# A step of a recurrence woven with two expert layers: seven portions of expert work in place of eight, A as the inverse's left factor, the first inverses by halves

**Profiler page.** How to read it: one execution, slowest core, us unless ns; L and a number is a source line. 1 busy time by engine, 2 the same in 40 slices (tenths; PEclk the granted TensorE clock), 3 DMA queues, 4 the chain that set the end, 5 groups by cost and what they waited for, 6 DMA issues and landing times.

```text
span 1177.4 us, 50439 instructions
## 1 busy us (share of the span) xinstructions
PE 1135.9 (96%) x22388; PEld 1069.0 (91%) x22388; DVE 548.1 (47%) x962; ACT 613.1 (52%) x1492; POOL 624.8 (53%) x703
## 2 busy tenths in 40 slices
PE   6779899999999999999999999999999999999999
PEld 6668899999999999998999999999999999999898
DVE  5666534634544544543553463463454454443120
ACT  2545565455456455455555546536645645545535
POOL 7544755357257247346356445635725734634747
PEclk7889999999999999999999999999999999999999
DMA  5434433134142233333332323313314233221322
GB/s 151 125 103 145 118 92 111 49 104 119 42 118 78 85 101 84 94 90 82 99 97 75 105 62 103 112 47 102 110 53 114 81 87 98 81 56 45 83 59 68
DMA packets 111063, 106.77 MB, mean 91 GB/s; under 512 B 51712, under 2 KB 93952, under 8 KB 110848
## 3 DMA queue, kind: packets, MB, share of 16 engines
q1 hardware_dynamic: 110848, 103.56, 31.0%
HBM read 95.65 MB, written 3.93 MB: 85 GB/s over the span
## 4 chain that ended last, share of the span: by engine, by line
PE 90%; DVE 4%; POOL 2%; ACT 1%; DMA 1%; issue 1%; SPq 0%; DVEq 0%; ACTq 0%; POOLq 0%
PE bank L623 35%; PE bank L491 20%; PE bank L671 15%; PE bank L650 6%; PE bank L508 3%; PE bank L515 3%; PE bank L569 2%; PE bank L531 2%; PE bank L597 2%; PE bank L521 2%; DVE t_b L874 2%; DMA room<-wo 1%; ACT x_b L701 0%; DVE room L939 0%; DMA room<-wi 0%
## 5 line engine op out<-in xcount | busy, mean ns | idle before, releaser
L478 POOL TENSOR_TENSOR wl<-room,wh 128x320 fp32r<-128x320 f32 x264 | 244.2, 928 | 49.4 <-ACT wh L701 46.2
L468 POOL TENSOR_TENSOR gl<-room,gh 128x256 fp32r<-128x256 f32 x192 | 146.4, 764 | 161.0 <-ACT room L800 160.3
L874 DVE TENSOR_TENSOR t_b<-bank,level 128x512 bf16<-128x512 f32 x120 | 82.5, 687 | 238.7 <-PE bank L491 236.5
L474 POOL TENSOR_TENSOR hl<-room,hh 128x256 fp32r<-128x256 f32 x72 | 62.0, 861 | 234.5 <-ACT hh L701 234.5
L701 ACT ACTIVATE wh<-room 128x320 fp32r<-128x320 f32 x264 | 123.9, 470 | 101.0 <-PE bank L671 47.3
L701 ACT ACTIVATE x_b<-bank 128x512 bf16<-128x512 f32 x120 | 71.7, 598 | 145.0 <-PE bank L491 144.2
L800 ACT ACTIVATE gh<-bank 128x256 fp32r<-128x256 f32 x192 | 73.7, 384 | 100.9 <-PE bank L623 100.2
L671 PE MATMUL bank<-wh,gh 128*128 128x320 f32 x384 | 121.9, 317 | 0.0
L623 PE MATMUL bank<-x_hi,w_hi 128*128 128x256 f32 x648 | 117.9, 290 | 1.6 <-DVE x_hi L930 1.4
L671 PE MATMUL bank<-wl,gh 128*128 128x320 f32 x384 | 118.3, 308 | 0.0
L671 PE MATMUL bank<-wh,gl 128*128 128x320 f32 x384 | 118.2, 308 | 0.0
(11 more groups left out here) (124 smaller groups left out, 2618.3 us busy)
## 6 DMA issues: line engine op xcount, KB each, us to landing
room<-wo SPq DMA_DIRECT2D x264, 160.0 KB, 2.2
st<-bk SPq DMA_DIRECT2D x24, 512.0 KB, 4.1
dec<-wdec SPq DMA_DIRECT2D x24, 260.0 KB, 3.9
ak<-a_in SPq DMA_DIRECT2D x48, 128.0 KB, 4.1
r<-rv_in SPq DMA_DIRECT2D x24, 256.0 KB, 2.5
v<-rv_in SPq DMA_DIRECT2D x24, 256.0 KB, 2.9
tv<-vt_in SPq DMA_DIRECT2D x48, 80.0 KB, 2.6
vu<-vt_in SPq DMA_DIRECT2D x48, 80.0 KB, 2.8
```

The source lines that it names most:

```text
L468: pool.tensor_tensor(gl[:, n % M2 % GT, :], gr[:, n % GR, :], gh[:, n % M2 % GT, :], ALU.subtract).then_inc(gl_ok, 1)
L474: pool.tensor_tensor(hl[:, m, :], h_t[:, (u * M1 + m) % HR, :], hh[:, m, :], ALU.subtract).then_inc(hl_ok, 1)
L478: pool.tensor_tensor(wl[:, n % WS, :], wr[:, n % WR, :], wh[:, n % WS, :], ALU.subtract).then_inc(wl_ok, 1)
L874: nc.vector.tensor_tensor(t_b[:, :, :], pt(P_T), wide(level_mask[x]), ALU.mult).then_inc(e_t, 1)
```

**Old kernel.**

- time, median of 3: 1179.68 us (1176.84 to 1180.12)
- profiled execution: 1179.59 us, span 1177.4 us
- TensorE busy: 1135.9 us, 96% of the span
- GpSimd, ScalarE, VectorE busy: 624.8, 613.1, 548.1 us
- chain that ended last: TensorE 90%, VectorE 4%, GpSimd 2%
- TensorE busy in 0 to 100 us: 73.3 us
- TensorE busy in 800 to 1100 us: 298.9 us of 300

**Reference program.**

```python
for t in range(S):                                   # S = 768, head_dim = 40
    y[:, :, t] = einsum('bhd,bhde->bhe', rt, state)
    Sa = einsum('bhde,bhe->bhd', state, at)
    state = state * wt[:, :, None, :] - einsum('bhd,bhe->bhde', Sa, bt)
    state = state + einsum('bhd,bhe->bhde', vt, kt)
x = y.transpose(0, 2, 1, 3).reshape(B * S, H * D)    # 3072 x 320
x = maximum(maximum(x @ w1, x @ w2), x @ w3) @ w_out # 320 -> 768 -> 320
h = x @ w_in                                         # 320 -> 2048
out = (h * tanh(log1p(exp(min(h, 20))))) @ w_out2    # 2048 -> 320 (h itself above 20)
```

**Patch.** Slot 14 loses its portion, so that the experts of a unit are dealt to 14 portions in place of 16: the middle product (`x2`) is one portion instead of two, and what follows has seven instead of eight. The left factor of the levels (`n_b`) is now A = I + N in place of N: at step 0 VectorE, later GpSimd, adds the identity before ScalarE copies, the mask of the first level keeps the diagonal, and so the first `g` starts its sums afresh and the seed is no longer summed into the second bank. The inverses of steps 0 to 2 are done in two halves of the heads with banks of their own. In units other than the last the second maximum of the chunks 2, 3 and 4 is issued on VectorE behind the next mask.

```diff
+EARLY = 3
-        SLOT = ("z P", "u", "P", "s", "sum ru", "P", "y", "decay S0 P O0", "s0", "S1 S2 P O1", "ak", "S3 P O2", "rv", "S4 P", "bt kt P", "")
+        SLOT = ("z P", "u", "P", "s", "sum ru", "P", "y", "decay S0 P O0", "s0", "S1 S2 P O1", "ak", "S3 P O2", "rv", "S4 P", "bt kt", "")
-        PORTIONS = parts([("h", m, j) for m in range(M1) for j in range(3)], 6) + parts([("x2", k, 0) for k in range(M1)], 2)
+        PORTIONS = parts([("h", m, j) for m in range(M1) for j in range(3)], 6) + [[("x2", k, 0) for k in range(M1)]]
+        def shares(g):
+            return (slice(0, NPP // 2), slice(NPP // 2, NPP)) if g < EARLY else (slice(0, NPP),)
+        SECOND = {P_T: 5, P_X: 6, P_XT: 7}
+        def of_share(bk, i):
+            return bk if i == 0 else SECOND[bk]
+        def through(n, per):
+            return n + min(n, EARLY * per)
+        def upto(per, n, g, i):
+            return through(n, per) + i + 1
+        BEHIND = (2, 3, 4)
...
 # GpSimd
+                    if n == LEVELS[0]:
+                        done(pool.tensor_tensor(m[:, :], m[:, :], eye_b[:, :], ALU.add))
-                if kind == "n":
-                    pool.wait_ge(n_ok, g + 1)
+                if kind == "n" and g > 0:
+                    pool.wait_ge(e_n, g + 1)
                     pool.tensor_tensor(nf[:, :, :], nf[:, :, :], wide(eye), ALU.add).then_inc(a_ok, 1)
...
 # TensorE
-                    tiles(P_X, xt_b, eyes(eye_b), start="first").then_inc(p_x, 1)
-                    tiles(P_XT, eyes(eye_b), xt_b, start="first")
+                    for i, pps in enumerate(shares(g)):
+                        tiles(of_share(P_X, i), xt_b, eyes(eye_b), start="first", pairs=pps).then_inc(p_x, 1)
                 if kind == "t":
                     pe.wait_ge(n_ok, g + 1)
-                    pe.wait_ge(e_x, NX * g + 1 + k)
-                    tiles(P_T, n_b, x_b).then_inc(p_t, 1)
+                    for i, pps in enumerate(shares(g)):
+                        pe.wait_ge(e_x, upto(NX, NX * g + k, g, i))
+                        tiles(of_share(P_T, i), n_b, x_b, pairs=pps).then_inc(p_t, 1)
                 if kind == "g":
+                    for i, pps in enumerate(shares(g)):
+                        pe.wait_ge(e_t, upto(NL, NL * g + k, g, i))
+                        pe.wait_ge(e_xt, upto(NL, NL * g + k - 1, g, i) if k else through(NL * g, NL))
+                        if k < NL - 1:
+                            tiles(of_share(P_X, i), xt_b, t_b, start="none" if k else "first", pairs=pps).then_inc(p_x, 1)
+                        tiles(of_share(P_XT, i), t_b, xt_b, start="none" if k else "first", pairs=pps).then_inc(p_xt, 1)
...
 # ScalarE
-                if kind == "n":
-                    act.wait_ge(e_n, g + 1)
+                if kind == "seed":
+                    for i, pps in enumerate(shares(g)):
+                        act.wait_ge(p_x, upto(NX, NX * g, g, i))
+                        copy(x_b[:, pps, :], pt(of_share(P_X, i))[:, pps, :]).then_inc(e_x, 1)
+                if kind == "seed":
+                    act.wait_ge(a_ok, g + 1)
                     copy(n_b[:, :, :], nf[:, :, :]).then_inc(n_ok, 1)
...
 # VectorE
+                    if g == 0:
+                        dve.wait_ge(e_n, 1)
+                        nc.vector.tensor_tensor(nf[:, :, :], nf[:, :, :], wide(eye), ALU.add).then_inc(a_ok, 1)
...
+                if kind == "t" and x in BEHIND and unit_of(g) is not None:
+                    maximum(unit_of(g), x, 2)
...
-                if kind == "h" and j > 0:
+                if kind == "h" and j > 0 and not (j == 2 and m in BEHIND and u < UNITS - 1):
+                    maximum(u, m, j)
```

More of the change, by code:

```diff
@@ L211, in unit_of @@
             return (g - 1) // 2 - 1 if g % 2 and g >= 3 else None
+        BEHIND = (2, 3, 4)
+        assert all(PREP[FILLED[m] + 1] == ("t", m) for m in BEHIND)
         def ends(g):
@@ L261, in schedule @@
             run("store", UNITS - 1, 0)
-        NC_FIRST, NC_ALL, NZERO = 11, 45, 2
+        NC_FIRST, NC_ALL, NZERO = 11, 46, 2
         @block.sync
@@ L483, in _, with tiles @@
         def _(pe):
-            def tiles(bk, lhs, rhs, n=C, start="each", passes_on=False):
+            def tiles(bk, lhs, rhs, n=C, start="each", passes_on=False, pairs=slice(0, NPP)):
                 o, final = pt(bk), None
-                for pp in range(NPP):
+                for pp in range(pairs.start, pairs.stop):
                     for rr in HALF:
-                        fresh = start == "each" or (start == "first" and pp == 0)
+                        fresh = start == "each" or (start == "first" and pp == pairs.start)
                         final = nc.tensor.matmul(o[rr, pp, 0:n], lhs[rr, pp, :], rhs[rr, pp, 0:n], start=fresh,
@@ L534, in prepare @@
                     pe.wait_ge(x0_ok, g + 1)
-                    pe.wait_ge(e_x, NX * g)
+                    pe.wait_ge(e_x, through(NX * g, NX))
                     pe.wait_ge(e_yt, g)
-                    tiles(P_X, xt_b, eyes(eye_b), start="first").then_inc(p_x, 1)
-                    tiles(P_XT, eyes(eye_b), xt_b, start="first")
+                    for i, pps in enumerate(shares(g)):
+                        tiles(of_share(P_X, i), xt_b, eyes(eye_b), start="first", pairs=pps).then_inc(p_x, 1)
                 if kind == "t":
                     pe.wait_ge(n_ok, g + 1)
-                    pe.wait_ge(e_x, NX * g + 1 + k)
-                    tiles(P_T, n_b, x_b).then_inc(p_t, 1)
+                    for i, pps in enumerate(shares(g)):
+                        pe.wait_ge(e_x, upto(NX, NX * g + k, g, i))
+                        tiles(of_share(P_T, i), n_b, x_b, pairs=pps).then_inc(p_t, 1)
                 if kind == "g":
[L544 to L548, removed]
+                    for i, pps in enumerate(shares(g)):
[4 more added lines that the diff above has]
+                        tiles(of_share(P_XT, i), t_b, xt_b, start="none" if k else "first", pairs=pps).then_inc(p_xt, 1)
                 if kind == "x0":
-                    pe.wait_ge(e_xt, NL * (g + 1))
-                    tiles(P_X, xt_b, eyes(eye_b), start="first").then_inc(p_x, 1)
+                    pe.wait_ge(e_xt, through(NL * (g + 1), NL))
+                    tiles(P_X, xt_b, eyes(eye_b), start="first").then_inc(p_x, len(shares(g)))
                 if kind == "r":
                     pe.wait_ge(a_ok, g + 1)
-                    pe.wait_ge(e_x, NX * g + NL + 1)
+                    pe.wait_ge(e_x, through(NX * g + NL + 1, NX))
                     tiles(P_T, nf, xf).then_inc(p_r, 1)
@@ L563, in prepare @@
                     tiles(P_X, xt_b, rl_b, start="none")
-                    tiles(P_X, yt_b, t_b, start="none").then_inc(p_x, 1)
+                    tiles(P_X, yt_b, t_b, start="none").then_inc(p_x, len(shares(g)))
                 if kind == "ak":
@@ L600, in chain @@
                     pe.wait_ge(e_z, g + 1)
-                    pe.wait_ge(e_x, NX * (g + 1))
+                    pe.wait_ge(e_x, through(NX * (g + 1), NX))
                     pe.wait_ge(e_bt, g + 1)
@@ L703, in run @@
             def run(kind, g, x):
-                if kind == "n":
-                    act.wait_ge(e_n, g + 1)
+                if kind == "seed":
[4 more added lines that the diff above has]
+                    act.wait_ge(a_ok, g + 1)
                     copy(n_b[:, :, :], nf[:, :, :]).then_inc(n_ok, 1)
-                if kind == "seed":
-                    act.wait_ge(p_x, NX * g + 1)
-                    copy(x_b[:, :, :], pt(P_X)).then_inc(e_x, 1)
                 if kind == "g":
                     if x < NL - 1:
[L712 to L715, removed]
+                        for i, pps in enumerate(shares(g)):
+                            act.wait_ge(p_x, upto(NX, NX * g + 1 + x, g, i))
+                            copy(x_b[:, pps, :], pt(of_share(P_X, i))[:, pps, :]).then_inc(e_x, 1)
+                    for i, pps in enumerate(shares(g)):
+                        act.wait_ge(p_xt, upto(NL, NL * g + x, g, i))
+                        copy(xt_b[:, pps, :], pt(of_share(P_XT, i))[:, pps, :]).then_inc(e_xt, 1)
                 if kind == "yt":
@@ L719, in run @@
                 if kind in ("x0", "c"):
-                    act.wait_ge(p_x, NX * g + NL + (1 if kind == "x0" else 2))
-                    copy(xf[:, :, :], pt(P_X)).then_inc(e_x, 1)
+                    act.wait_ge(p_x, through(NX * g + NL + (1 if kind == "x0" else 2), NX))
+                    copy(xf[:, :, :], pt(P_X)).then_inc(e_x, len(shares(g)))
                 if kind == "bt":
@@ L869, in run @@
                     nc.vector.tensor_tensor(nf[:, :, :], pt(P_T), wide(lower), ALU.mult).then_inc(e_n, 1)
+                    if g == 0:
+                        dve.wait_ge(e_n, 1)
+                        nc.vector.tensor_tensor(nf[:, :, :], nf[:, :, :], wide(eye), ALU.add).then_inc(a_ok, 1)
                 if kind == "t":
                     if g == 0:
```

(15 more changed lines are left out.)

**After the run.** The edit cost 6.2% of the run time.

The changed kernel takes 1252.01 us (median of 4, 1246.08 to 1256.68) where the kernel before takes 1178.96 us (median of 4 as well): a ratio of 1.0625, with a 95% interval of 1.0586 to 1.0664. The profiled execution took 1256.68 us, with a span of 1254.9 us. The seed product is gone (22004 matmuls in place of 22388), and yet TensorE is busy for longer, 1163.4 us in place of 1135.9 us, and idle for 91.5 us in place of 41.5 us.

A forecast was written before the change was run, and what follows sets the result against it. TensorE was taken as the bound from about 110 to 1130 us, so work removed and new waits count in full. 1179.7 us less 18 of gains plus 39 of waits and arrears gave about 1200 us, range 1176 to 1214.

The forecast's parts named there:

- the uncovered product: Slot 14, last product c right after the transposes: TensorE waits some 1.6 us for GpSimd's subtraction, 34 us in 21 steps.
- longer arrears: GpSimd and ScalarE: six middle-product chunks in a row and the next unit's token split one slot earlier add 5 us.
- the gains: Time taken from TensorE by seed product, change-over, mask and start: together 18 us.
- the seed product: Second seed product's 16 matmuls removed from TensorE: 0.25 us a step, 6 us in 24 steps.
- one change-over less a step: One portion less a step saves TensorE a change between kinds of matmuls, perhaps 0.1 us each, 2 us.
- behind the mask: Steady part: the maximum moved behind the mask returns 3 of the 5.5 us TensorE waits for masked t_b.
- at the start: First 100 us: halves of the heads overlap waits for masked t_b and the copies of x_b, xt_b, n_b; 7 us.
- The strongest way to the other side: GpSimd catches up in longer portions, wait only 0.4 us a step, start gives 10 us: 1168 us; chance of faster 0.22.

**Why the prediction was wrong.**

**The cause.** The forecast was 1200 us (1176 to 1214), and the kernel took 1252. Slot 14's portion of expert work covered the last product of the inverse, which needs a subtraction by GpSimd. With this portion alone put back into the changed kernel it took 1167.97 us in place of 1252.01 us, and the wait for GpSimd in the steady part fell from 47.9 us to nothing; with the portion alone taken out of the kernel before it took 1275.4 us. In the profiled executions of the changed kernel and of the one with the portion back, whose spans lie 89.5 us apart, TensorE is idle for 54 us longer, 48 us of it before that product in 21 steps and 3.7 us in small waits for GpSimd's low half of the activations, and it loses 32 us more to the lower clock, 29 us of it at 15 of these waits.

**The direction and the place were right.** The prediction said that the kernel would be slower. It named the uncovered product, and that GpSimd would still be at the expert work of the slot before.

**The wait was sized too small.** It was read as 1.6 us from two steps of the trace before, for 21 steps, with 5 us more in all for longer arrears: 39 us. It came out at 2.28 us a step, 48 us, and the small waits on top. In the ten steps in which the portion ahead of it ends the work of a unit, seven waits were 1.6 us, as read; in the eleven in which that portion is all six chunks of the middle product, they were 2.1 to 3.9 us. The weights arrive too late for ScalarE: its idle time that ended with a weight transfer rose from 8.0 us (6 times) to 42.7 us (33 times), and with the portion back it is 11.7 us (11 times). Each high half that comes late makes GpSimd's low half late, and the subtraction stands behind these in GpSimd's queue. This link is read from the traces; it was not tried by itself. With the subtraction on VectorE the stretch from the transposes to the product shrank from 3.37 to 1.72 us and the kernel took 1201.47 us, which shows whose arrears they were.

**The step that failed: the clock was left out.** The sum took 1.6 us of idle time as 1.6 us. In one step of this kernel's trace such a stretch of 2.1 us was followed by nearly 7 us at a granted clock of 0.50, and half of that is lost; most falls cost half as much. By the missing share of the clock it is 32 us in all, two thirds of the 48 us of waiting on top. Of the 52 us by which the kernel came out above the forecast the clock is the largest part; some 13 us are the waits that were sized too small, and 8 us the gains that were sized too high. With the wait filled by eight products whose results nobody reads the clock stayed at 1.00 from 150 to 1130 us and the time fell by 27 us, to 1224.91 us, although the stretch from the transposes to the product shrank only from 3.37 to 3.10 us, which is at most 6 us of it. The Trainium skill (TensorE: Matmul & The Clock Gate, "What's actually happening") says that the throttled clock is the default and that activity releases it, with 1.2 and 2.4 GHz as the two levels; the traces here agree, 0.50 and 1.00. The same page of the Trainium skill, "HAM oscillation — how this bites in real kernels", describes a loop that pays for the throttle again at each wait; here the clock fell at 15 of the 21 waits, which took 1.6 to 3.9 us. The kernel before, with 6.8 us of idle time in all between 150 and 1130 us, showed 1.00 there throughout.

**The gains were sized a little high.** The forecast was 18 us: 6 for the seed product, 2 for one change-over less a step, 3 behind the mask, 7 at the start. With the portion back the rest of the change is worth 10 us (ratio 0.9911, interval 0.9884 to 0.9938). The first expert product begins 4.7 us sooner there than before, at 93.2 us in place of 97.9; the wait for the masked `t_b` is 0.5 us shorter. The rest fits the removed products: over the last 19 steps the distance to the kernel before grows from 7.0 to 12.0 us in the profiled executions, 0.26 us a step, where the forecast had 0.25. The change-over was not to be had with that portion in place.

**The strongest way to the other side did not come.** It was that GpSimd catches up in the longer portions and the wait is only 0.4 us a step. No wait was under 1.59 us, and behind the portion with six chunks they were longer than read.

**What to carry to other kernels.**

Work that looks like mere filler between two products of a queue taken in order may be the cover for another engine's arrears: before it is moved, read when the releasing instruction ends against when the waiting one could start, in every kind of step, and ask what the regrouped work does to that other engine. Where TensorE runs without gaps at the full clock, a new gap that recurs can have a second price, as here: count the stretch at the lower clock that follows it, or fill the gap. A change of several parts should be timed by parts; here three of them gave 10 us and the fourth took 84.

**What the runs showed of the hardware.**

One wait of 2.1 us in a step of some 50 us was followed by a granted clock of 0.50. In that step the fall came behind the wait, which ended at 642.68 us: from 643 to 644 us the clock was still 1.00, from 644 to 645 us 0.55, and then 0.50. In some of the longest waits it came just before their end: from 848 to 849.59 us, the last part of a wait, it was 0.79. It did not come at every wait, and the length of the wait alone does not decide it: 4 of the 7 waits of 1.6 us had a fall, and 3 of 2.1 to 2.2 us had none. Nor does the sum of the waits: two kernels whose waits for GpSimd were 45.7 and 47.9 us between 110 and 1130 us lost 27 and 40 us to the clock in their steady parts. What decides it was not settled.
